# First half tile: another order of warming, rounding and pairs; last tile's sums turned and stored in halves

## What was changed

TensorE runs 8 warming products of 512 columns in place of 10 pairs of 384 and 192. It makes four low parts of w_in before x, and the last two after slot 0 of the first four pairs. Those four pairs go through all three slots; pairs 4 and 5 follow, each whole. ScalarE rounds x between its copies of the low parts and rounds the third piece of w_in behind that. VectorE's second softmax maximum stands behind the first transpose. For the last tile, the four last chunks' sums for out_b come first, then those for out_a; out_b is added and turned first, out_a in two halves of columns, each with a store of its own.

```diff
@@ -112,7 +112,7 @@
     TOGETHER, FIRST_GROUP = 6, 4
     LOW_COLS = IN_PIECE // 2
     LOW_PIECE = PIECES - 1
-    WARM_PRODUCTS = 10
+    WARM_PRODUCTS = 8
     MOVES = 16 * 2
     EARLY = 3
 
@@ -360,10 +360,15 @@
             with sp.Fori(1, PAIRS - 1) as i:
                 pair(i)
             pair(PAIRS - 1, last=True)
-            store(TILES - 1, 1)
+            for half, n in enumerate(COL_HALVES):
+                a, b = n.start // L, n.stop // L
+                sp.wait_ge(sums_turned, (TILES - 1) * 2 + 2)
+                sp.wait_ge(out_ready, TILES + half)
+                sp.dma_start(out_lanes[:, (TILES - 1) * TD + a * DQ:(TILES - 1) * TD + b * DQ],
+                             rows_out[1][:, a:b, :].rearrange("p j d -> p (j d)")).then_inc(out_stored[1], 16)
 
             for half in range(2):
-                sp.wait_ge(out_stored[half], 16 * PAIRS)
+                sp.wait_ge(out_stored[half], 16 * (PAIRS + half))
 
 
         @block.gpsimd
@@ -500,6 +505,11 @@
                     if last:
                         done.then_inc(h_ready, 1)
 
+            def whole_pair(p):
+                for low_x, low_w in ((False, False), (False, True), (True, False)):
+                    for slot in range(SLOTS):
+                        first_slot(p, slot, low_x, low_w)
+
             def clear_banks(banks):
 
                 for r, rows in enumerate(ROW_HALVES):
@@ -508,49 +518,44 @@
             def unit_0():
 
 
-                together = range(TOGETHER)
-                for pairs in (range(0, FIRST_GROUP), range(FIRST_GROUP, TOGETHER)):
-                    if pairs.start == 0:
-                        pe.wait_ge(lows_taken, 2)
-                        clear_banks(h_bank[0:2])
-                        pe.wait_ge(first_high_ready, 1)
-                        for p in pairs:
-                            first_slot(p, 0, False, False)
-                        pe.wait_ge(first_low_ready, 1)
-                        for p in pairs:
-                            first_slot(p, 0, True, False)
-                        for p in pairs:
-                            pe.wait_ge(lows_taken, p + 1)
-                            first_slot(p, 0, False, True)
-                    else:
-                        pe.wait_ge(lows_taken, TOGETHER)
-                        clear_banks(out_b)
-                        for p in pairs:
-                            first_slot(p, 0, False, False)
-                            first_slot(p, 0, True, False)
-                            first_slot(p, 0, False, True)
+                first, then = range(0, FIRST_GROUP), range(FIRST_GROUP, TOGETHER)
+                pe.wait_ge(lows_taken, 2)
+                clear_banks(h_bank[0:2])
+                pe.wait_ge(first_high_ready, 1)
+                for p in first:
+                    first_slot(p, 0, False, False)
+                pe.wait_ge(first_low_ready, 1)
+                for p in first:
+                    first_slot(p, 0, True, False)
+                for p in first:
+                    pe.wait_ge(lows_taken, p + 1)
+                    first_slot(p, 0, False, True)
+                for k in then:
+                    make_low(k)
                 pe.wait_ge(first_high_swapped, MOVES)
-                for p in together:
+                for p in first:
                     first_slot(p, 1, False, False)
                     first_slot(p, 1, False, True)
                 pe.wait_ge(early_low_swapped[0], MOVES)
-                for p in together:
+                for p in first:
                     first_slot(p, 1, True, False)
                 pe.wait_ge(first_high_rem_moved, MOVES)
-                for p in together:
+                for p in first:
                     first_slot(p, 2, False, False)
                     first_slot(p, 2, False, True)
                     if p == 0:
                         pe.wait_ge(early_low_rem_moved[0], MOVES)
                     first_slot(p, 2, True, False)
+                pe.wait_ge(lows_taken, TOGETHER)
+                clear_banks(out_b)
+                for p in then:
+                    whole_pair(p)
 
                 pe.wait_ge(w_in_split, 1)
                 pe.wait_ge(g_high_ready, 4)
                 clear_banks(h_bank[0:2])
                 for p in range(TOGETHER, CHUNK_PAIRS):
-                    for low_x, low_w in ((False, False), (False, True), (True, False)):
-                        for slot in range(SLOTS):
-                            first_slot(p, slot, low_x, low_w)
+                    whole_pair(p)
 
                 pe.wait_ge(w_out_split, 1)
                 for j in range(G_RING):
@@ -591,20 +596,23 @@
 
             pe.wait_ge(warm_set, 1)
             for _ in range(WARM_PRODUCTS):
-                nc.tensor.matmul(h_bank[3][:, 0:2 * D], warm[:, 0:P], warm[:, 0:2 * D], start=True, stop=True)
-                nc.tensor.matmul(h_bank[2][:, 0:D], warm[:, P:2 * P], warm[:, 0:D], start=True, stop=True)
+                nc.tensor.matmul(h_bank[3][:, :], warm[:, 0:P], warm[:, :], start=True, stop=True)
             clear_banks(h_bank[2:4])
             pe.wait_ge(identity_set, 2)
             pe.wait_ge(minus_identity_set, 1)
-            for k in range(TOGETHER):
+            for k in range(FIRST_GROUP):
                 make_low(k)
             unit_0()
             unit_steps(1, 0, 0, RIGHT, MOVES, (0, 0, LEFT, False), taken=False)
             unit_steps(2, 1, 1, WHOLE, MOVES, (1, 0, RIGHT, True))
             for i in range(1, PAIRS):
                 pair(i)
-            for p in (6, 7):
-                second_pair(TILES, TILES - 1, p, WHOLE)
+            last_chunks = range(CH - 4, CH)
+            for j in last_chunks:
+                pe.wait_ge(g_low_ready, TILES * CH + (j + 1))
+                sums_rem(j, (j % G_RING, WHOLE), WHOLE)
+            for j in last_chunks:
+                sums_main(j, (j % G_RING, WHOLE), WHOLE)
 
 
         @block.scalar
@@ -683,11 +691,11 @@
             round_in(1)
             take_low(0)
             take_low(1)
+            take_low(2)
+            round_first_x(X_MAIN)
+            take_low(3)
+            round_first_x(X_REM)
             round_in(2)
-            take_low(2)
-            take_low(3)
-            round_first_x(X_MAIN)
-            round_first_x(X_REM)
             act.wait_ge(softmax_steps, 2)
             nc.scalar.activation(gen_exp[:, first:], gen_exp[:, first:], ACT.Exp).then_inc(exp_ready, 1)
             take_low(4)
@@ -724,7 +732,12 @@
             with act.Fori(1, PAIRS - 1) as i:
                 pair(i)
             pair(PAIRS - 1, last=True)
-            copy_parts(TILES - 1)
+            done = (TILES - 1) * 2
+            act.wait_ge(sums_ready, done + 1)
+            nc.scalar.activation(part_b[:, :], out_b[1][:, :], ACT.Copy).then_inc(parts_copied, 1)
+            act.wait_ge(sums_ready, done + 2)
+            for n in COL_HALVES:
+                nc.scalar.activation(part_a[:, n], out_a[1][:, n], ACT.Copy).then_inc(parts_copied, 1)
 
 
         @block.vector
@@ -901,7 +914,6 @@
             nc.vector.memset(zeros[:, :], 0.0).then_inc(zeros_set, 1)
             softmax_max(0, FIRST_ITEMS, first_steps, gen_first_loaded)
             softmax_shift(0, FIRST_ITEMS, first_steps)
-            softmax_max(0, LATER_ITEMS)
             softmax_sum(0, FIRST_ITEMS, first_steps, first_exp_ready)
             softmax_scale(0, FIRST_ITEMS, first_steps)
 
@@ -912,6 +924,7 @@
             for op_no in range(WIDE):
                 conv_wide(0, 0, LEFT, op_no)
             turn_x(0, LEFT, WIDE)
+            softmax_max(0, LATER_ITEMS)
             softmax_shift(0, LATER_ITEMS)
             split_first_x(X_MAIN)
             split_first_x(X_REM)
@@ -1010,8 +1023,21 @@
                 odd_tile(i)
             even_tile(PAIRS - 1, last=True)
             odd_tile(PAIRS - 1, last=True)
-            take_out(TILES - 1)
-            turn_out(TILES - 1, 1, 16 * (PAIRS - 1))
+            rows, done = rows_out[1], (TILES - 1) * 2
+            dve.wait_ge(out_stored[1], 16 * (PAIRS - 1))
+            dve.wait_ge(parts_copied, done + 1)
+            nc.vector.tensor_tensor(sum_b[:, :], out_b[0][:, :], part_b[:, :], ALU.add).then_inc(out_taken, 1)
+            dve.wait_ge(out_taken, done + 1)
+            nc.vector.transpose(rem_rows[:, :, :], sum_b[:, :].rearrange("p (j n) -> p j n", n=L)).then_inc(sums_turned, 1)
+            dve.wait_ge(sums_turned, done + 1)
+            nc.vector.tensor_tensor(rows[:, :, DM:DQ], rem_rows[:, :, 0:DR], rem_rows[:, :, DR:DM], ALU.add
+                                    ).then_inc(sums_turned, 1)
+            for half, n in enumerate(COL_HALVES):
+                dve.wait_ge(parts_copied, done + 2 + half)
+                nc.vector.tensor_tensor(sum_a[:, n], out_a[0][:, n], part_a[:, n], ALU.add).then_inc(out_taken, 1)
+                dve.wait_ge(out_taken, done + 2 + half)
+                nc.vector.transpose(rows[:, rows_of(n), 0:DM], sum_a[:, n].rearrange("p (j n) -> p j n", n=L)
```

(1 more changed line is left out.)

## The program it belongs to

```python
w = np.exp(weight_gen - np.max(weight_gen, axis=-1, keepdims=True))
w = w / (np.sum(w, axis=-1, keepdims=True) + 1e-09)        # (4, 4096, 8, 7)
x_pad = np.concatenate([np.zeros((B, 6, D)), x], axis=1)   # x: (4, 4096, 192)
out = np.einsum('bshk,bskhg->bshg', w, x_pad[:, idx, :].reshape(B, S, 7, 8, 24))
x = out.reshape(16384, 192)
h = x @ w_in                                               # 192 x 2048
return (h * (1.0 / (1.0 + np.exp(-h))) @ w_out)            # 2048 x 192
```

## The kernel as it stood

| what | value |
|---|---|
| median time | 1139.47 us |
| profiled execution's own time | 1139.33 us |
| span of its profile | 1137.4 us |
| TensorE (PE) busy | 1120.5 us, 99% |
| VectorE (DVE) busy | 907.9 us, 80% |
| ScalarE (ACT) busy | 660.8 us, 58% |
| DMA, share of the span on the chain | 1% |

### One profiled run, no edit

One profiled execution on the slowest core, in us unless ns is written; L12 is line 12 of the kernel. 1 busy time (PEld: TensorE's weight loads), 2 busy tenths in 40 slices (PEclk: granted clock), 3 DMA queues, 4 the chain that ended last, 5 costly groups with the idle time before them and its releaser, 6 DMA issues.

```text
span 1137.4 us, 25015 instructions
## 1 busy us (share of the span) xinstructions
PE 1120.5 (99%) x10078; PEld 932.4 (82%) x10078; DVE 907.9 (80%) x1341; ACT 660.8 (58%) x1253; POOL 17.3 (2%) x36
## 2 busy tenths in 40 slices
PE   7999999999999999999999999999999999999997
PEld 6888888888888888888888888888888888888886
DVE  7979878788787877878878788887888788787742
ACT  6656646564565656556565565646656565465553
POOL 4100000000000000000000000000000000000000
PEclk9999999999999999999999999999999999999999
DMA  6302122212122211222211222121222111221010
GB/s 203 76 29 76 59 67 71 79 43 64 44 71 79 71 42 52 57 79 71 70 43 52 65 71 79 52 60 42 68 79 71 47 50 55 79 70 50 17 52 15
DMA packets 34518, 71.61 MB, mean 63 GB/s; under 512 B 6224, under 2 KB 9920, under 8 KB 34432
## 3 DMA queue, kind: packets, MB, share of 16 engines
q1 hardware_dynamic: 32496, 66.21, 19.8%
q0 software_dynamic: 1344, 3.45, 1.1%
q10 hardware_dynamic: 592, 0.60, 0.2%
HBM read 24.10 MB, written 12.58 MB: 32 GB/s over the span
## 4 chain that ended last, share of the span: by engine, by line
PE 94%; DVE 4%; ACT 1%; DMA 1%; ACTq 0%; issue 0%; SPq 0%
PE h_bank L436 15%; PE h_bank L413 15%; PE h_bank L415 15%; PE out_a L450 10%; PE out_a L454 10%; PE out_a L452 10%; PE out_b L465 10%; PE out_b L463 10%; DVE g_low L871 1%; DVE terms L802 1%; DMA x_high<-x_high 1%; DVE terms L832 0%; DVE terms L807 0%; PE h_bank L594 0%; PE h_bank L498 0%; DVE conv L837 0%
## 5 line engine op out<-in xcount | busy, mean ns | idle before, releaser
L626 ACT ACTIVATE g_full<-h_bank 128x512 f32<-128x512 f32 (+1 forms) x512 | 305.3, 596 | 440.6 <-PE h_bank L436 440.6
L871 DVE TENSOR_TENSOR g_low<-g_full,g_high 128x512 fp32r<-128x512 f32 (+1 forms) x512 | 345.5, 676 | 213.3 <-ACT g_high L627 213.1
L627 ACT ACTIVATE g_high<-h_bank 128x512 fp32r<-128x512 f32 (+1 forms) x512 | 306.8, 599 | 0.0
L413 PE MATMUL h_bank<-x_high,w_in_high 64*128 64x512 f32 (+1 forms) x1536 | 296.7, 383 | 2.8 <-DMA x_high<-x_high 2.8
L415 PE MATMUL h_bank<-x_high,w_in_low 64*128 64x512 f32 (+1 forms) x1536 | 296.5, 383 | 0.0
L436 PE MATMUL h_bank<-x_low,w_in_high 64*128 64x512 f32 (+1 forms) x1536 | 213.5, 383 | 0.0
L450 PE MATMUL out_a<-g_high,w_out_high 64*128 64x512 f32 (+1 forms) x1056 | 203.9, 382 | 1.7 <-DVE sum_a L877 0.8
L452 PE MATMUL out_a<-g_high,w_out_low 64*128 64x512 f32 (+1 forms) x1056 | 203.2, 380 | 0.0
L454 PE MATMUL out_a<-g_low,w_out_high 64*128 64x512 f32 (+1 forms) x1056 | 203.2, 380 | 0.0
L463 PE MATMUL out_b<-g_high,w_out_rem 64*128 64x512 f32 (+1 forms) x1056 | 202.7, 380 | 0.0
L465 PE MATMUL out_b<-g_low,w_out_rem 64*128 64x512 f32 (+1 forms) x1056 | 202.7, 380 | 0.0
(11 more groups left out here) (96 smaller groups left out, 499.7 us busy)
## 6 DMA issues: line engine op xcount, KB each, us to landing
x_win<-in_x_lanes SPq DMA_DIRECT2D x31, 528.0 KB, 3.7
x_high<-x_high SPq DMA_DIRECT2D x124, 128.0 KB, 2.9
x_low<-x_low SPq DMA_DIRECT2D x120, 128.0 KB, 3.0
out_lanes<-rows_out SPq DMA_DIRECT2D x32, 384.0 KB, 2.3
gen<-in_gen_lanes SPq DMA_DIRECT2D x15, 224.0 KB, 3.7
w_out_raw<-in_w_out_main POOLq DMA_DIRECT2D x2, 512.0 KB, 5.9
w_in_raw<-in_w_in_main POOLq DMA_DIRECT2D x8, 64.0 KB, 3.1
w_out_rem_raw<-in_w_out_rem POOLq DMA_DIRECT2D x2, 256.0 KB, 6.9
```

The lines of the kernel that those rows point to most:

```text
L413: nc.tensor.matmul(h[r], w_in_high[rows, slot, cols], xh[rows, x_slot, n], start=slot == 0, stop=False)
L626: nc.scalar.activation(g_full[:, c % G_RING, n], h, ACT.Silu)
L627: nc.scalar.activation(g_high[:, c % G_RING, n], h, ACT.Silu).then_inc(g_high_ready, 1)
L871: nc.vector.tensor_tensor(g_low[:, s, n], g_full[:, s, n], g_high[:, s, n].bitcast(F32), ALU.subtract).then_inc(g_low_ready, 1)
```

## On the chip

New time over old: 0.9972, so close to no change.

The changed kernel took 1135.94 us in the median of 7 runs (1133.95 to 1137.36), the kernel before 1139.06 us (1138.49 to 1139.52): a ratio of 0.9972, with an interval of 0.9960 to 0.9983. So 3.1 us were gained, where 2.1 were forecast. The times of the changed kernel lie 3.4 us apart, those of before 1.0 us here; in 31 and in 14 further executions the kernel before lay 3.2 and 2.9 us apart (1137.76 to 1140.92 us and 1137.72 to 1140.60 us), so the width alone says little. The profiled execution of the changed kernel was the slowest of the seven, at 1137.36 us; what follows is read from it, and holds for the others only as far as is said.

What follows compares the result with a forecast made beforehand. Loads and ScalarE-TensorE exchanges were taken to bound the kernel before 24.7 us, then VectorE, from about 85 us TensorE alone; 0.9 us (opening) plus 1.2 us (end) gave 2.1 us, so 1137.4 us, range 1136.2 to 1138.9.

Steps and rivals of the forecast that it cites:

- 0.9 us from the opening: Opening: VectorE gains 0.6 to 1.1 us, say 0.9 us, and passes it on.
- 1.2 us from the end: Behind the last product: 1.0 us saved by out_b under the last products, perhaps 0.2 us on the smaller last store.
- TensorE starts its low products 1.7 us earlier: Opening: eight warming products take about 3.8 us, not 5.5 us, so low products can start some 1.7 us earlier.
- x was rounded 2.6 us earlier, not 1.5: Opening: x was estimated to be rounded 1.5 us earlier.
- the fear that they would be slow: Opening: low products come slowly if TensorE speeds up at 11.3 us as before, losing part of the 1.7 us.
- the first SiLU comes near 21 us: Opening: first SiLU near 21 us, before at 22.24, limited by ScalarE's own queue.
- VectorE's queue has almost no gaps until TensorE takes over: Until about 85 us: the opening's gains must pass through VectorE's nearly gapless queue; from there TensorE alone bounds.
- The strongest way to the other side: Pairs four and five hold TensorE, moves collide with loads; second unit's x_high move lands 3 us later: 1141.5 us; slower 0.05.

## Review

### Why the direction was right and the size wrong

The forecast was 2.1 us, 0.9 us from the opening and 1.2 us from the end; 3.1 us were measured. The end gave what was forecast. The term that was mis-sized is the 0.9 us of the opening: it was taken as VectorE's gain, passed on by a rigid chain, and the opening gave about 2.0 us.

The main cause: what the opening is worth is decided by two moves of x that TensorE waits for, the swap in the first half tile and the move of the third unit's x at 52 to 59 us, and by the half clock that can follow each wait. The kernel before waited 2.75 us for the second and then ran 3.4 us at a granted clock of 0.50. In the one profiled execution of the changed kernel (1137.36 us, the slowest) the swap landed at 20.5 us, TensorE idled 3.19 us and ran 5.7 us at 0.50 (1.2 GHz), and the third unit's move was issued 2.6 us later than before. It came out 0.7 us ahead all the same, because that move took 3.68 us in place of 5.83 us and no half clock followed it. With 768 KB of weights issued behind the first moves, and nothing else changed, there was no wait for the swap, the clock stayed at 1.00 behind both moves, and the kernel took 1134.18 us (1133.93 to 1134.45) where the changed kernel took 1135.94 us (1133.95 to 1137.36).

The changed kernel's quickest executions, 1133.95 and 1134.40 us, agree with that time and had a mean granted clock of 1.000 and 0.999, the slowest 0.997. They were not profiled, so that they had an early swap and an early third move is inferred and not seen; nor was an execution near the median.

The change has two parts, and each was measured with the other taken out. The new end alone gave 1.1 us (1138.00 beside 1139.12 us; the interval of the ratio, 0.9980 to 1.0000, just reaches no gain), the new opening alone 1.4 us (1137.71 us). Together they gave 3.1 us; the excess of 0.6 us over the sum is within the scatter of some 3 us.

Point by point:

- That the end saves 1.2 us behind the last product was right: 1.1 us in the medians, 1.4 us in the profiles. The out_b work is hidden under TensorE's last products, and one half of a copy, addition and transpose no longer stands on the path.
- That TensorE starts its low products 1.7 us earlier was right (1.8 us), and x was rounded 2.6 us earlier, not 1.5. The low products ran at their old pace of 0.82 us each from 10.45 us on (the first took 0.93 us), so the fear that they would be slow was unfounded.
- That the first SiLU comes near 21 us, limited by ScalarE's queue, was wrong for the profiled execution: it came at 24.83 us, behind the swap. This is the first step that failed. The prediction left the swap's landing time as it was, 2.7 us in the kernel before. It took 6.8 us from the end of its issue. With 768 KB of the weights out of its way the SiLU came at 21.56 us, straight behind ScalarE's own work, as forecast.
- That VectorE gains about 0.9 us and passes it on is the term that failed. With 768 KB of the weights held back VectorE turned the third unit's x 0.74 us earlier, close to the forecast, but TensorE's last product ended at 1127.42 us, 4.0 us before that of the kernel before: 0.75 us from the earlier issue, 2.14 us from the shorter move, 1.1 us from the clock. The prediction had named the move, at 5.83 us, as part of the chain, but said that VectorE's queue has almost no gaps until TensorE takes over, and priced neither the move's length nor the half clock behind it as something that could change. In the kernel before VectorE stands idle for 8.0 us there, from 55.8 to 63.8 us, behind that move and TensorE's slow products. In the profiled execution of the changed kernel VectorE turned that x 2.6 us later, not 0.9 us earlier, so the time that came near the forecast there (1137.36 us against 1137.4 us) did so by luck: a loss and two gains that the sum did not have.
- The strongest way to the other side, a collision of the moves with loads, did occur in the profiled execution, but in the first half tile and not in the third unit, and it did not cost the time it was feared to.

VectorE's first row behind that gap in the kernel before, with the idle time and what ended it:

```profile
63.82 0.69 DVE L871 TENSOR_TENSOR g_low<-g_full,g_high 128x512 fp32r<-128x512 f32 x1 [8.00 <-ACT g_high L627]
```

What the half clock alone is worth can be read between two points of the profiles: from the landing of the third unit's move to the product with which TensorE takes the chain over from VectorE (58.51 and 83.22 us in the kernel before), 24.3 to 24.7 us pass in the three profiles with half clock behind the move, and 23.2 to 23.6 us in the five without. So it cost 0.7 to 1.5 us. When TensorE was kept busy through that wait in the kernel before, the clock stayed at 1.00 and the median fell by 1.1 us, but the interval of the ratio (0.9984 to 1.0003) includes no gain.

Why the third unit's move takes 3.7 us in some kernels and up to 5.8 us in others was not tested, but the traces of all eight kernels separate cleanly. They have a queue marked "instruction" that moves single packets of 16 KB, one each time TensorE has started some 115 to 150 further products. Times are in microseconds, from each kernel's profiled execution; the fourth column says how long after the end of the move's issue the packet starts:

| kernel | warming and filling products before the move | move: start, length, landing | packet behind the start |
|---|---|---|---|
| before | 20 | 52.68, 5.83, 58.51 | 0.6 |
| the new end alone | 20 | 53.04, 5.30, 58.34 | 0.7 |
| before, second wait filled | 20 | 53.12, 5.65, 58.77 | 0.6 |
| changed, old warming put back | 20 | 53.09, 5.56, 58.65 | 0.7 |
| changed, first wait filled | 22 | 53.41, 4.85, 58.26 | 0.6 |
| changed | 8 | 55.30, 3.68, 58.98 | 2.7 |
| the new opening alone | 8 | 54.62, 3.71, 58.33 | 2.7 |
| changed, half of w_out later | 8 | 51.93, 3.69, 55.62 | 2.7 |

The queues of the kernel before from 53.25 to 53.50 us, with that packet, which takes 1.47 us, and from 55.5 to 58.5 us, with the few last packets of the move, the last of them at 57.8 us:

```profile
q1 hardware_dynamic: 48, 0.07, 76.2%
q8 instruction: 1, 0.02, 36.8%
...
q0 software_dynamic: 114, 0.27, 51.2%
q1 hardware_dynamic: 6, 0.01, 1.8%
```

With half of w_out later, none of the move's packets ran after 55 us. So where the packet falls early into the move, the move takes 1.2 to 2.1 us more; where it falls near or behind the move's last packet, it does not. That this packet holds them up is an inference: the packed traces do not name the DMA engine, GpSimd's moves of the low part are in the air at the same time in every kernel, and no run shifted the packet alone.

This also limits what the runs with products of zeros show. With the old, longer warming put back and all else changed, the kernel took 1138.33 us, no better than with the new end alone; with 14 products of zeros in the first wait it took 1136.99 us. Both edits also put the number of products ahead of the move back to 20 or more, and both got the longer move back. So whether the opening's gain comes from the earlier start or from the smaller number of warming products is open; one would have to warm as briefly as the changed kernel, but with 20 products.

### What to carry to other kernels

When a stage is started earlier, ask what its first transfer will find in the DMA queues: a small move that others wait for should be issued ahead of large loads that are needed later, and its old landing time holds only for its old place. A wait on the chain with half clock behind it is worth more than its own length when a change can close it, so price it before calling the chain rigid. And a run that adds products to fill or to lengthen something changes more than the time they take: compare the length of every transfer on the chain before calling such a run a clean test. When executions scatter, measure how far those of the old kernel scatter in as many executions before reading a cause into it.

### What the hardware showed

- Idle times of TensorE of 2.2 us (the new end alone), 2.5 us (the old warming), 2.75 us (the kernel before), 2.88 us (the new opening alone) and 3.19 us (the changed kernel) were each followed by some microseconds at a granted clock of 0.50. Ones of 0.6 to 1.8 us were not. The Trainium skill says in "TensorE: Matmul & The Clock Gate", section "What's actually happening", that the block which watches the activity runs freely and does not start anew with the kernel, so that the point of change varies between runs. The scatter here would fit that, but no run here isolates it.
- The same swap of two blocks of 64 KB took up to 6.8 us from the end of its issue in the changed kernel, at most 2.5 us with 768 KB of the weights held back, and at most 2.8 us in the kernel before, where it was issued 2.6 us later. The Trainium skill ("DMA: Bandwidth & Descriptors", section "Queues, rings and completion order") says that each DMA engine takes the queues it has work for in turn, a packet at a time. The trace fits that: SyncE's swap slowed down although the loads stood in GpSimd's queue. It does not explain the last 1.5 us of the swap, when both queues together took 8% of the engines' time.
- A 16 KB packet of the queue marked "instruction" occupied 1.1 to 1.7 us around the third unit's move, and where it started 0.6 to 0.7 us behind the start of the move the move took 4.85 to 5.83 us, where it started 2.7 us behind 3.7 us, in eight profiles of eight.
- The page's granted clock reads 1.00 from the first warming product on, but eight products of 512 columns took 3.78 us at the start (0.47 us each), and fourteen of the same shape took 3.33 us at 17 us (0.24 us each). In the first microseconds the durations, not the clock row, tell TensorE's pace.
